# First steps reordered: w_in's first split on VectorE, loads in another order, p with v by head, unread products in TensorE's order

**Profile.** The page is one execution under the profiler, slowest core; times in us unless marked ns, Lnnn a source line. Parts: engine busy times, 40 slices in busy tenths (PEclk is TensorE's granted clock), DMA queues, the critical chain, the costliest instruction groups (busy, mean ns, idle before and its releaser), DMA issues. The chain is left out here.

```text
span 884.8 us, 15973 instructions
## 1 busy us (share of the span) xinstructions
PE 828.3 (94%) x4496; PEld 725.1 (82%) x4497; DVE 397.8 (45%) x1207; ACT 362.8 (41%) x880; POOL 201.7 (23%) x288
## 2 busy tenths in 40 slices
PE   5689999999999999999999999569999999999992
PEld 4579998898899889988899999547888888888872
DVE  6146654454445444544553333555526161455412
ACT  4435554334433443344333222515625263555423
POOL 2737641112111211121112001121111111111111
PEclk9789999999999999999999999889999999999995
DMA  9951222111211121112003400016643341655110
GB/s 174 260 177 36 57 50 72 37 35 35 71 35 35 36 58 48 37 37 72 20 1 72 155 1 1 36 38 225 220 144 124 109 160 47 231 214 216 60 39 22
DMA packets 100531, 77.33 MB, mean 87 GB/s; under 512 B 78364, under 2 KB 79521, under 8 KB 100466
## 3 DMA queue, kind: packets, MB, share of 16 engines
q1 hardware_dynamic: 92098, 64.28, 24.5%
q0 software_dynamic: 4624, 11.32, 4.1%
q10 hardware_dynamic: 3744, 0.92, 0.6%
HBM read 142.39 MB, written 11.44 MB: 174 GB/s over the span
## 5 line engine op out<-in xcount | busy, mean ns | idle before, releaser
L1197 PE MATMUL banks<-xh,win_h 128*128 128x384 f32 x384 | 137.1, 357 | 2.1 <-POOL xl L512 2.1
L1199 PE MATMUL banks<-xh,win_l 128*128 128x384 f32 x384 | 130.7, 340 | 0.0
L1198 PE MATMUL banks<-xl,win_h 128*128 128x384 f32 x384 | 130.1, 339 | 0.0
L905 DVE TENSOR_TENSOR gf<-banks,gf 128x384 f32<-128x384 f32 x96 | 53.5, 557 | 153.9 <-ACT gf L687 153.9
L687 ACT ACTIVATE gf<-banks 128x384 f32<-128x384 f32 x96 | 47.2, 492 | 183.9 <-PE banks L1199 183.9
L1197 PE MATMUL banks<-wout_h,gh 128*128 128x512 f32 x288 | 119.2, 414 | 0.0
L1199 PE MATMUL banks<-wout_h,gl 128*128 128x512 f32 x288 | 113.6, 394 | 0.0
L1198 PE MATMUL banks<-wout_l,gh 128*128 128x512 f32 x288 | 112.7, 391 | 0.0
L502 POOL TENSOR_TENSOR sm<-sm,rr 128x384 f32<-128x384 f32 x48 | 42.0, 874 | 298.6 <-DVE rr L856 298.6
L909 DVE TENSOR_TENSOR gl<-gf,gh 128x384 fp32r<-128x384 f32 x96 | 55.1, 574 | 112.4 <-ACT gh L694 107.7
L694 ACT CAST gh<-gf 128x384 fp32r<-128x384 f32 x96 | 49.2, 512 | 128.4 <-PE banks L1199 127.2
(11 more groups left out here) (185 smaller groups left out, 1485.9 us busy)
## 6 DMA issues: line engine op xcount, KB each, us to landing
w1raw<-in_moe_w_dram SPq DMA_DIRECT2D x104, 512.0 KB
w2raw<-in_moe_w_dram SPq DMA_DIRECT2D x104, 512.0 KB
x_rows<-x SPq DMA_DIRECT2D x6, 768.0 KB, 3.8
wout_raw<-in_moe_w_out_dram SPq DMA_DIRECT2D x4, 1024.0 KB, 6.9
win_raw<-in_moe_w_in_dram SPq DMA_DIRECT2D x3, 1024.0 KB, 10.0
vw<-in_v_dram SPq DMA_DIRECT2D x16, 192.0 KB, 3.0
qk<-in_q_dram SPq DMA_DIRECT2D x30, 96.0 KB, 2.6
qk<-in_k_dram SPq DMA_DIRECT2D x30, 96.0 KB, 2.7
```

Of the source, the lines that this page charges most:

```text
L905: dve.tensor_tensor(gf[c % 2][:], psH[c % 2], gf[c % 2][:], ALU.subtract).then_inc(g_ready, 1)
L1197: pe.matmul(to, sh, mh, start=start, stop=False)
L1198: pe.matmul(to, sh, ml, start=False, stop=False)
L1199: return pe.matmul(to, sl, mh, start=False, stop=stop)
```

**Starting point.**

| what | value |
|---|---|
| time, median of 3 runs | 885.0 us (882.24 to 886.79) |
| profiled execution, time and span | 886.58 us, 884.8 us |
| TensorE busy in the span | 828.3 us, 94% |
| TensorE busy, 20 to 25 / 40 to 45 / 45 to 50 us | 1.09 / 2.91 / 3.16 of 5.00 us |
| granted clock, 25 to 30 / 45 to 50 / 50 to 55 us | 0.50 / 0.72 / 0.66 |
| TensorE busy and clock, 100 to 200 us | 99.97 of 100.00 us, 1.00 |
| first product with w_in (L1197) starts | 43.92 us |
| VectorE, ScalarE, GpSimd busy | 45%, 41%, 23% |

**Reference program.**

```python
# q, k, v: (4, 8, 576, 64)
scores = where((rel >= 0) & (rel < 64), q @ k.T / sqrt(64), -1e9)
attn = softmax(scores) @ v                     # (4, 8, 576, 64)
x = attn.transpose(0, 2, 1, 3).reshape(2304, 512)
h = x @ w_in                                   # w_in: 512 x 2048
x = (h - tanh(h)) @ w_out                      # w_out: 2048 x 512
e = argmax(normalised(x) @ normalised(expert_emb).T / tau)   # of 8
out = gate * (maximum(x @ w1[e], 0) @ w2[e])   # w1: 512 x 1024, w2: 1024 x 512
```

**Change tried.** VectorE splits w_in's first two chunks after its own first steps, with semaphores of its own, and GpSimd no longer does. On the start's queues ScalarE issues all keys of the first groups, SyncE all q and then all v. p with v is a matmul for each head, 64 x 64 outputs each, in place of one of 128 x 128 for the pair of heads, half of which was not read. TensorE's wait for the cleared pads moves from its start to the first score. `keep_busy` puts products of the identity with itself, into a bank where nobody reads them, at the start, in the last steps of the first loop, and behind that loop.

```diff
@@ -207,6 +207,7 @@
         table_cleared = sem("table_cleared")
         first_qk_loaded, first_v_loaded = sems("first_qk_loaded", PAIRS + 1), sems("first_v_loaded", PAIRS)
         qk_loaded, v_loaded = sems("qk_loaded", 2), sems("v_loaded", 2)
+        first_win_high, first_win_split = sem("first_win_high"), sem("first_win_split")
         win_loaded, win_high, win_split = sems("win_loaded", 5), sem("win_high"), sem("win_split")
         qk_transposed, qk_evacuated = sem("qk_transposed"), sem("qk_evacuated")
         carried = sem("carried")
@@ -403,10 +404,9 @@
             load_q(sp, 0, (1, GB, 2 * GB), first_qk_loaded[0])
             for u in range(1, PAIRS):
                 load_q(sp, u, parts(u)[0], first_qk_loaded[u])
-                load_k(sp, u, parts(u)[0], first_qk_loaded[u])
             sp.wait_ge(pads_zeroed, 2)
-            load_v(sp, 2, first_v_loaded[2])
-            load_v(sp, 3, first_v_loaded[3])
+            for u in range(PAIRS):
+                load_v(sp, u, first_v_loaded[u])
             load_win(0)
             load_qk_unit(PAIRS)
             load_wout(0)
@@ -517,7 +517,7 @@
                 i = next(i for i in range(5) if WIN_COLS[i + 1] > c * P)
                 pool.wait_ge(win_loaded[i], 16)
                 pool.tensor_copy(win_h[:, :, cols], win_raw[:, :, cols]).then_inc(win_high, 1)
-                pool.wait_ge(win_high, c + 1)
+                pool.wait_ge(win_high, c - 1)
                 pool.tensor_tensor(win_l[:, :, cols], win_raw[:, :, cols], win_h[:, :, cols], ALU.subtract).then_inc(win_split, 1)
 
             def constants(part):
@@ -558,8 +558,6 @@
             for j in range(FIRST + 5):
                 if 3 <= j < FIRST + 3:
                     normalise(j - 3)
-                if j in (4, 5):
-                    split_w_in(j - 4)
                 if 5 <= j:
                     split_x(j - 5)
 
@@ -660,9 +658,8 @@
 
             load_k(act, 0, (0, 0, GB), first_qk_loaded[PAIRS])
             load_k(act, 0, (1, GB, 2 * GB), first_qk_loaded[0])
-            act.wait_ge(pads_zeroed, 2)
-            for u in range(2):
-                load_v(act, u, first_v_loaded[u])
+            for u in range(1, PAIRS):
+                load_k(act, u, parts(u)[0], first_qk_loaded[u])
             for j in range(FIRST + 5):
                 if 1 <= j < FIRST + 1:
                     exp(j - 1)
@@ -872,6 +869,14 @@
                     invert(j - 3)
                 if masks:
                     mask_max(j - 1, [1, 2])
+
+
+            dve.wait_ge(win_loaded[0], 16)
+            for c in range(2):
+                cols = slice(c * P, (c + 1) * P)
+                dve.tensor_copy(win_h[:, :, cols], win_raw[:, :, cols]).then_inc(first_win_high, 1)
+                dve.wait_ge(first_win_high, c + 1)
+                dve.tensor_tensor(win_l[:, :, cols], win_raw[:, :, cols], win_h[:, :, cols], ALU.subtract).then_inc(first_win_split, 1)
 
             def pieces(s):
                 if (g := begun(s, 0)) is not None:
@@ -1118,7 +1123,6 @@
         @block.tensor
         def _(pe):
             pe.wait_ge(ident_made, 1)
-            pe.wait_ge(pads_zeroed, 2)
 
             def transpose_qk(g):
                 u, a = g // 2, g % 2
@@ -1138,6 +1142,8 @@
 
             def score(g):
                 i, hp = g % 2, pair_of(g)
+                if g == 0:
+                    pe.wait_ge(pads_zeroed, 2)
                 pe.wait_ge(qk_evacuated, g + 1)
                 if g < FIRST:
                     wait(pe, maxed, g - 1)
@@ -1167,19 +1173,34 @@
                 elif a == 0:
                     pe.wait_ge(v_loaded[u % 2], 16 * sum(loads_of_v(before) for before in earlier(u)))
                 for v in range(GB):
-                    last = pe.matmul(psO(g)[:, v, :], vw[buffer_of(u)][:, GB * a + v, :, :].rearrange("p h d -> p (h d)"), pT[g % 2][:, v, :],
-                                     start=True, stop=True)
+                    for h in range(2):
+                        own = slice(h * D, (h + 1) * D)
+                        last = pe.matmul(psO(g)[own, v, own], vw[buffer_of(u)][:, GB * a + v, h, :], pT[g % 2][:, v, own],
+                                         start=True, stop=True)
                 last.then_inc(attended, 1)
 
+
+
+
+            def keep_busy(times):
+                for _ in range(times):
+                    pe.matmul(banks[:, 0, 0:P], ident[:], ident[:], start=True, stop=True)
+
+            keep_busy(8)
             for j in range(FIRST + 5):
                 if j < FIRST:
                     transpose_qk(j)
                 if 1 <= j < FIRST + 1:
                     score(j - 1)
                 if 4 <= j < FIRST + 4:
+                    if j >= FIRST:
+                        keep_busy(3)
                     transpose_p(j - 4)
                 if 5 <= j:
+                    if j >= FIRST:
+                        keep_busy(2)
                     attend(j - 5)
+            keep_busy(8)
 
             def pieces(s):
                 if (g := begun(s, LAG_ATTEND)) is not None:
@@ -1202,8 +1223,10 @@
                 u = FC * n + c
                 if c == 0:
                     pe.wait_ge(x_split, FIRST * n + FIRST)
-                if n == 0:
-                    pe.wait_ge(win_split, c + 1)
+                if n == 0 and c < 2:
+                    pe.wait_ge(first_win_split, c + 1)
+                elif n == 0:
+                    pe.wait_ge(win_split, c - 1)
 
                 wait(pe, g_ready, u - 1)
                 cols = slice(c * P, (c + 1) * P)
```

**Estimate beforehand.** TensorE was taken as the limit, without a gap from 60 to about 500 us. Start gains of 3.9, 1, 3.2 and 1 us, about 9, less 1 to 2 for p with v, gave 877 us, range 868 to 889.

**Effect.** The edit saved 0.88% of the run time.

The changed kernel took 877.34 us (median of 4 runs, 876.48 to 878.56), against 885.45 us before in the same comparison: ratio 0.9912, with a 95% interval of 0.9886 to 0.9938. It is faster by 8.1 us, 0.9%.

What follows compares the result with a forecast made beforehand.

Steps and rivals of the forecast that it cites:

- this stall: First loop, transposes at 24.91 us: TensorE's 3.9 us wait for GpSimd's normalisation goes, plus about 1 us of half-clock stretch.
- That it reaches the end in full: TensorE is busy without a gap from 60 to about 500 us, so the start's gain reaches the end in full.
- p with v by head: All 48 groups: twelve half-width instructions replace six, costing 0.02 to 0.05 us a group, 1 to 2 us in all.
- The loads: At the start, keys on ScalarE's queue, ahead of v, may bring 1 us.
- The clock: First products with w_in: unread products in the waits ahead keep the clock up, 21 x 0.15 = 3.2 us.
- The way to 902 us: p with v: 0.11 us an instruction however narrow, 40 saturated groups grow 0.66 us each, 26 us; slower overall: chance 0.14.

**Why the prediction was right, and which of its steps missed.**

**The main cause.** The kernel became 8.1 us faster (885.45 to 877.34 us), chiefly since GpSimd no longer waits for the first chunk of w_in in front of a softmax normalisation that TensorE needs. Undone alone in the changed kernel, that part costs 5.6 us (882.94 us); added alone to the kernel before, it gives 3.8 us (885.1 to 881.34 us). So roughly a half to two thirds of the gain is this part. The prediction read this stall off the two timelines, 3.91 us of TensorE behind 4.25 us of GpSimd, and added 1 us for the half-clock work behind it: 4.9 us. The first product with w_in moved by 5.5 us with the part undone, and by 5.0 us with it alone. The step held. That the splits had to go to VectorE was not tried against GpSimd doing them behind its own loop. In the changed kernel GpSimd's last split of x ended at 35.89 us, and its first split of a chunk behind it took 1.9 us; by an estimate from these rows the first product, at 35.94 us, would have started about 1.9 us later.

**That it reaches the end in full** held nearly. TensorE was 9.3 us ahead at the first product with w_out (49.70 us for 59.02), 8.5 us at the last ranks (the small products that number the rows of each expert, the last of them at 558.9 us in the changed kernel), and 8.0 us at the end. Of the loss, 0.6 us lies in the saturated part and belongs to p with v by head (below); 0.5 us lies behind it, where single executions differ by up to 4 us.

**The loads** were taken at 1 us, from ScalarE issuing the keys ahead of v. This term was too small: with the old order put back, TensorE stood 2.40 and 1.07 us for keys, the first product with w_in came 1.4 us later, and the time rose by 2.3 us (879.68 us, an interval that overlaps with the changed kernel's). TensorE's timeline of the kernel before shows a wait of 2.21 us for keys, which would have sized it:

```profile
10.44 0.90 PE L1136 MATMUL banks<-ident,qk 128*128 128x128 f32 x3 [2.21 <-DMA qk<-in_k_dram]
```

TensorE's wait for the cleared pads, moved in the same change, played no part: without unread products the changed kernel's first transposes started at 4.34 us, the kernel before's at 4.43, both released by the load of q.

**The clock is the step that missed.** The prediction had unread products keep the clock up under both first chunks of w_in: 21 products x 0.15 us = 3.2 us. The count was a little high: the trace before has 18 products 0.32 us apart, nine in each chunk, and the two blocks took 2.8 us more than at full pace. And only the first chunk was helped. Its block, from the first product to the transposes behind it, went from 3.58 to 2.19 us; the second chunk's still took 3.73 us (3.59 before), with 0.32 us between products. Between the two lies a wait of 2.08 us, for VectorE's evacuation of the next group's transposes, and the change puts nothing there. With nine more unread products in that wait, the second chunk ran at 0.17 us a product and the first product with w_out came 1.5 us earlier (876.62 us, which the times alone do not part from 877.34). Behind the same wait unfilled, the second chunk began at half pace in four profiled kernels (the changed one, the one with GpSimd's split back, the one with the old loads, and VectorE's split alone), fell to it after its third product in the kernel before, and ran at full pace in two (p with v by pair, and no unread products at all). In the last of these the first chunk had been slow, but so it had with VectorE's split alone, where the second was slow too, so a slow first chunk does not spare the second. So one half of the term was there, 1.4 us; the other was lost behind a wait that nothing filled, likely because of it, which single executions don't prove. In the times, the unread products as a whole are worth 3.0 us (880.29 us without them); the trace of that kernel, taken in one of its fastest executions, shows only 0.3 us of it by the first product with w_out. Its slower executions had a mean granted clock of 0.965 to 0.971, against 0.975 to 0.979 in the changed kernel; where in them the rest arises stays open.

**p with v by head** was put at 1 to 2 us of loss, by instructions whose time goes with the width of the stationary operand, plus a small fixed part. With the pair of heads in one product again the time was the same (877.2 us). In the traces by head costs 0.6 to 0.7 us between the first and the last ranks (367.3 to 367.5 us in five kernels by head, 366.7 to 366.9 in three with pairs), so the small loss was there, at the lower end. The first product with w_in came 0.7 us earlier by head, which the prediction did not have, and 0.6 us of it arose where GpSimd's and VectorE's work overlapped differently. One reading in this step was off: eight instructions with 8 moving columns take 0.82 us from start to next start, 0.10 each; the 0.96 us used for them is their length with the end of the last, and was set beside a distance between starts. The conclusion, that the rate did not go with the moving width, stands. The way to 902 us, 0.11 us an instruction however narrow, did not come: twelve took 0.50 us, and 0.70 us with what they add to the products in front of and behind them, 0.06 us each. The Trainium skill (TensorE: Matmul & The Clock Gate, section LDWEIGHTS) has the time of a weight load go with its columns, columns / 1.2 in ns; worked out from this, an estimate, 53 ns for 64 and 107 ns for 128. The trace agrees at the full width, 0.11 us an instruction; at half width the twelve stand 0.04 us apart, below the estimate, and come to 0.06 us only with the neighbours' part.

**The sum came out right partly by luck.** Forecast: 4.9 + 3.2 + 1, less 1 to 2. By undoing each part: 5.6 + 3.0 + 2.3, and nothing for p with v, 10.9 us against a whole of 8.1. The split and the loads gave more than their terms and p with v cost less, which covered the half of the clock term that failed. Whether the parts add up is not shown by the times: without VectorE's split the others together give 2.7 us (885.64 to 882.94), and on top of it 4.0 (881.34 to 877.34), but each such difference is uncertain by 1 to 3 us. In single traces they nearly do: undone one by one, the split, the loads and p with v by head move the first product with w_in by 5.5, 1.4 and 0.7 us, and the unread products by nothing, 7.6 of the 8.0 us.

**What to carry to other kernels.**

When an engine waits for work of GpSimd, look at what GpSimd did just before: an in-order engine with 23% of busy time can hold up the whole chain by waiting for a load that nobody needs yet. Move the early-placed work behind the loop, to an engine that is done by then. Count what unread products give only for the work directly behind them; behind the next wait of 2 us that nothing filled, the pace was halved from the start in four of seven traces, and soon after in a fifth. And undo each part by itself, and follow one instruction through the traces beside the times: the medians put the parts at 10.9 us for a whole of 8.1, the start of one product at 7.6 of 8.0.

**What the runs showed of the hardware.**

Narrower products took their gain from their neighbours. In the steady part each 64-wide product of p with v was cheaper, but the product ahead of the group grew from 0.23 to 0.33 us, and the eight behind it from 0.82 to 0.91 us. The weight loads of the changed kernel and of the kernel before (timeline of weight loads) show a part of it:

```profile
256.39 0.43 PEld L1178 LDWEIGHTS banks<-pT,vw 128*64 128x64 f32 x12 [0.36 <-ACT pT L642]
```

```profile
265.07 0.80 PEld L1170 LDWEIGHTS banks<-pT,vw 128*128 128x128 f32 x6
```

At full width the first load began 0.17 us ahead of its product (265.24 us); at half width both began at 256.39 us. So it was in the groups between 60 and 500 us: 0.14 to 0.24 us ahead in the 37 read at full width, and within 0.01 us of the product in 39 of the 40 read at half width.

VectorE's new splits slowed GpSimd while they overlapped. Timelines of VectorE and GpSimd in the changed kernel:

```profile
26.99 0.83 DVE L879 TENSOR_TENSOR win_l<-win_raw,win_h 128x512 fp32r<-128x512 f32 x1
27.74 0.81 DVE L877 CAST win_h<-win_raw 128x512 fp32r<-128x512 f32 x1
28.59 1.20 DVE L879 TENSOR_TENSOR win_l<-win_raw,win_h 128x512 fp32r<-128x512 f32 x1
```

```profile
27.35 0.92 POOL L512 TENSOR_TENSOR xl<-xraw,xh 128x192 fp32r<-128x192 f32 x1
28.23 1.00 POOL L502 TENSOR_TENSOR sm<-sm,rr 128x384 f32<-128x384 f32 x1
29.18 0.80 POOL L510 CAST xh<-xraw 128x192 fp32r<-128x192 f32 x1
30.07 0.59 POOL L512 TENSOR_TENSOR xl<-xraw,xh 128x192 fp32r<-128x192 f32 x1
```

GpSimd's three operations take 0.59, 0.83 and 0.34 us elsewhere: 0.96 us lost in a row, one of them a normalisation that TensorE waited for. The Trainium skill (SBUF — State Buffer, section Who interferes with whom) states that a VectorE instruction with two inputs in SBUF contends with a GpSimd instruction that reads SBUF; the rows agree, VectorE's own subtract taking 0.83 and 1.20 us, against 0.69 for the same form later, at 42.31 us (L906), when GpSimd was idle. With VectorE's split alone in the kernel before, the same three kinds of operation took 0.77, 0.65 and 1.27 us in a row, 0.93 us more than alone, and TensorE stood 2.22 us for the normalisation among them. No run here had the splits on VectorE at another time, so what this costs the kernel was not measured.
